# Reordering the instruction lists of a chunked linear-attention stage

**Profiler page.** The page is one execution under the profiler, slowest core; times in us unless marked ns, Lnnn a source line. Parts: engine busy times, 40 slices in busy tenths (PEclk is TensorE's granted clock), DMA queues, the critical chain, the costliest instruction groups (busy, mean ns, idle before and its releaser), DMA issues.

```text
span 861.6 us, 15879 instructions
## 1 busy us (share of the span) xinstructions
PE 691.6 (80%) x4786; PEld 627.3 (73%) x4786; DVE 484.7 (56%) x1165; ACT 405.3 (47%) x747; POOL 274.3 (32%) x315
## 2 busy tenths in 40 slices
PE   1579869796996999268999999889990579999983
PEld 1367757685885888257899889889980579999983
DVE  5463765475664765525558458457436346567661
ACT  6564576457475464025346346346321335445450
POOL 4303103031130313332144444443214432255421
PEclk9687889698896999769999999999995689999997
DMA  8331441424222243135153343353220354455520
GB/s 299 69 110 39 112 144 43 113 75 145 42 75 40 75 136 108 38 114 168 38 175 101 127 173 102 127 177 100 100 74 31 98 182 157 156 189 176 197 85 19
DMA packets 68453, 97.60 MB, mean 113 GB/s; under 512 B 28066, under 2 KB 51116, under 8 KB 68396
## 3 DMA queue, kind: packets, MB, share of 16 engines
q1 hardware_dynamic: 57900, 82.03, 29.5%
q0 software_dynamic: 10496, 14.84, 5.3%
HBM read 86.79 MB, written 21.04 MB: 125 GB/s over the span
## 4 chain that ended last, share of the span: by engine, by line
PE 67%; issue 10%; ACT 9%; DVE 6%; DMA 3%; another core or an unknown queue 2%; POOL 1%; POOLq 0%; SPq 0%; ACTq 0%; DVEq 0%
PE bank L1760 7%; PE bank L1762 7%; PE bank L1761 7%; PE bank L1605 4%; PE bank L1777 4%; PE bank L1622 4%; PE bank L1778 4%; PE bank L1779 4%; PE bank L1591 3%; PE bank L1793 3%; PE bank L1639 3%; PE bank L1795 3%; PE bank L1794 3%; PE bank L1640 2%; PE bank L1552 2%
## 5 line engine op out<-in xcount | busy, mean ns | idle before, releaser
L1760 PE MATMUL bank<-xh,w1h 128*128 128x256 f32 (+3 forms) x384 | 126.9, 331 | 17.6 <-issue 12.1
L925 ACT ACTIVATE hh<-bank 128x256 fp32r<-128x256 f32 (+3 forms) x128 | 57.8, 451 | 153.5 <-PE bank L1762 134.6
L1761 PE MATMUL bank<-xh,w1l 128*128 128x256 f32 (+3 forms) x384 | 124.5, 324 | 0.0
L1762 PE MATMUL bank<-xl,w1h 128*128 128x256 f32 (+3 forms) x384 | 124.2, 324 | 0.0
L1343 DVE SCALAR_TENSOR_TENSOR hl<-bank,hh 128x256 fp32r<-128x256 f32 (+3 forms) x128 | 64.8, 506 | 81.9 <-ACT hh L925 54.9
L607 POOL DMA_INDIRECT out<-yg,idx_o x64 | 66.2, 1034 | 94.8 <-DVE yg L1404 52.0
L1760 PEld LDWEIGHTS bank<-xh,w1h 128*128 128x128 f32 x384 | 75.7, 197 | 23.7 <-issue 21.4
L1761 PEld LDWEIGHTS bank<-xh,w1l 128*128 128x128 f32 x384 | 75.7, 197 | 1.0
L1762 PEld LDWEIGHTS bank<-xl,w1h 128*128 128x128 f32 x384 | 75.6, 197 | 1.1
L1777 PE MATMUL bank<-hh,w2h 128*128 128x384 f32 (+1 forms) x192 | 68.3, 356 | 5.0 <-issue 3.8
L535 POOL TENSOR_TENSOR qk_t<-qk_t,ep 128x384 f32<-128x384 f32 x24 | 24.8, 1034 | 145.8 <-ACT em L737 109.0
(11 more groups left out here) (227 smaller groups left out, 1609.5 us busy)
## 6 DMA issues: line engine op xcount, KB each, us to landing
raw<-in_moe_w SPq DMA_DIRECT2D x32, 1536.0 KB, 7.4
a_t<-in_a SPq DMA_DIRECT2D x24, 384.0 KB, 4.9
qk_t<-in_qk SPq DMA_DIRECT2D x24, 384.0 KB, 3.4
x_a<-ysb SPq DMA_DIRECT2D x24, 196.0 KB, 1.9
vt<-in_v SPq DMA_DIRECT2D x24, 192.0 KB, 3.3
list<-nobody SPq DMA_DIRECT2D x2, 1536.0 KB, 8.2
out<-yg,idx_o POOLq DMA_INDIRECT x64
xg<-x_a,idx_g POOLq DMA_INDIRECT x32
```

Of the source, the lines that this page charges most:

```text
L925: a_.activation(hh[:, f, 0:n], U[f % 3][:, 0:n], ACT.Relu).then_inc(s_hh[m], 1)
L1760: t.matmul(U[f % 3][:, 0:n], wh, xh[:, k_, 0:n], start=k_ == 0, stop=False)
L1761: t.matmul(U[f % 3][:, 0:n], wl, xh[:, k_, 0:n], start=False, stop=False)
L1762: i = t.matmul(U[f % 3][:, 0:n], wh, xl[:, k_, 0:n], start=False, stop=k_ == KC - 1)
```

**Starting point.**

- median of 3 runs: 865.72 us (863.39 to 866.68)
- the profiled execution, its own time: 863.27 us
- its span in the profile: 861.6 us
- TensorE matmul busy: 691.6 us, 80%
- VectorE, ScalarE, GpSimd busy: 56%, 47%, 32%
- attention, by the last state update: 0 to some 351 us

**Reference program.**

```python
# q, k, v, a: batch 4, heads 8, sequence 768, head size 48
scale = np.minimum(mag, 0.999) / (mag + 1e-06)      # mag = |a|
for t in range(S):
    S_re = ar * S_re - ai * S_im + k[t] v[t]^T       # state, 48 x 48 per head
    S_im = ar * S_im + ai * S_re(old)
    y[t] = q[t] S_re
x = y reshaped to (3072, 384)
x = moe(x)     # router by argmax, 8 experts 384 -> 1024 -> 384, relu
x = moe2(x)    # the same with a skip score
```

**Patch.** The instructions are the same; their order in four lists is changed.

- **Chunks 1 to 3, VectorE.** `slopes(c + 2)` in step b = 2 comes ahead of `masked`. `pick` comes behind `state_sum` in every step. `sized(c + 2)` in step b = 3 comes behind `place`, `products`, `masked` and `state_sum`. In step b = 0 `bounded` and `clipped` come behind `masked`.
- **Chunks 1 to 3, ScalarE.** `angles(c + 2)` and `inverse_size(c + 2)` come behind `keys`.
- **Chunk 2.** `sized(2)` behind `products`; `bounded(2)` and `clipped(2)` in step 5; `inverse_size(2)` behind `keys`; `sums(2, 0)` to `sums(2, 2)` one place later in step 5 and `sums(2, 3)` in step 6, with `turns` and `decays` moved along.
- **Start.** ScalarE copies the first q and k between the four `sines`; `products(2)` stands ahead of step 0 and `products(3)` early in step 1; `slopes(1)` comes behind `masked(1)`.

```diff
 # ScalarE, ahead of step 0
-            for b in range(B):
-                sines(0, b, b + 1)
-            for n in range(2):
-                queries(n)
-                keys(n)
+            sines(0, 0, 1)
+            sines(0, 1, 2)
+            queries(0)
+            keys(0)
+            sines(0, 2, 3)
+            queries(1)
+            sines(0, 3, 4)
+            keys(1)
 # ScalarE, step(n)
                 if n == 5:
                     decays(2, 0)
-                    decays(2, 1)
...
-                if n == 4:
-                    inverse_size(2)
                 if n == 5:
-                    decays(2, 2)
+                    decays(2, 1)
...
-                if third and b == 2:
-                    angles(c + 2)
-                if third and b == 3:
-                    inverse_size(c + 2)
                 keys(n + 2)
...
                 if n == 4:
+                    inverse_size(2)
                     log_extra(2)
...
                 if n == 5:
+                    decays(2, 2)
                     decays(2, 3)
...
                 if third and b == 2:
                     square_w(c + 2)
+                    angles(c + 2)
                     exp_table()
                     log_w(c + 2)
                 if third and b == 3:
+                    inverse_size(c + 2)
                     log_extra(c + 2)
 # VectorE, ahead of step 0
-                if b in (1, 2):
+                if b:
                     products(b - 1)
             dve.wait_ge(s_const, 1)
             masked(0)
-            slopes(1)
 # VectorE, step(n)
-                if n == 4:
-                    sized(2)
                 if n == 6:
+                    turns(2, 2)
                     turns(2, 3)
...
-                if third and b == 3:
-                    sized(c + 2)
                 if b == 3:
                     place(c, 0)
...
-                if n > 2:
+                if n and n != 2:
                     products(n + 2)
-                if b == 0 and c and c + 1 < C:
+                if n == 4:
+                    sized(2)
+                if n == 5:
+                    bounded(2)
+                    clipped(2)
+                if third and b == 2:
+                    slopes(c + 2)
+                masked(n + 1)
+                if second and b == 0:
                     bounded(c + 1)
                     clipped(c + 1)
-                masked(n + 1)
+                if n == 0:
+                    slopes(1)
...
-                if n == 5:
-                    turns(2, 0)
+                state_sum(n)
                 if b == 2:
                     pick(c, 0)
                 if b == 0 and c:
                     pick(c - 1, 2)
-                state_sum(n)
-                if n < 3:
+                if third and b == 3:
+                    sized(c + 2)
+                if n == 2:
                     products(n + 2)
...
                 if n == 5:
-                    turns(2, 1)
+                    turns(2, 0)
...
-                if third and b == 2:
-                    slopes(c + 2)
...
                 if n == 5:
-                    turns(2, 2)
+                    turns(2, 1)
 # TensorE, step(n)
-                if n == 5:
-                    sums(2, 0)
+                if n == 6:
+                    sums(2, 3)
                 state(n)
...
                 if n == 5:
-                    sums(2, 1)
+                    sums(2, 0)
...
                 if n == 5:
-                    sums(2, 2)
+                    sums(2, 1)
...
                 if n == 5:
-                    sums(2, 3)
+                    sums(2, 2)
```

**Forecast.** It took two in-order lists beside TensorE, on VectorE and ScalarE, to bound these steps. Terms 3.5 + 6.9 + 22.7 + 2.8 - 0.6 = 35.3 us off 863.3 give 828, 830 as median; range 823 to 844.

**Effect.** Run time went down by 4.4%.

The changed kernel takes 828.19 us (median of 10 runs, 820.14 to 833.51) against 865.88 us: ratio 0.9556, interval 0.9522 to 0.9590, 38 us faster. The slowest of the ten, 833.51, counts as a slow run and is left out of the ratio; the others end at 831.64. 830 was forecast. The profiled execution took 824.25 us, its span is 822.6 us.

A forecast was written before the change was run, and what follows sets the result against it.

The forecast's parts named there:

- Step b = 3: Steps 7, 11, 15: place follows rows directly, state doesn't wait; 9.2 us per step, 22.7 us gained, bounds 14 and 25.
- Step b = 2: Steps 6, 10, 14: scores released earlier, slopes stretched by GpSimd; 1.4 us each in 10 and 14, 2.8 together.
- Step b = 0: Steps 8, 12, 16: masked ahead of bounded and clipped delays the first log sum; cost 0.6 us together.
- 6.9 us kept: Chunk 2's preparation, steps 4 to 6: scores(8) starts at 148.6 instead of 155.6; bounds 4 and 8 us.
- I take 3.5; bounds 1.5 and 4.5: Start: ScalarE's copies move into its gaps and end at 42.6, chunk 1's preparation follows earlier; 3.5 us gained.
- B: Rival, chance 0.22: TensorE's clock stays low, b = 3 steps near 12 us, b = 2 gains nothing; 21.5 us gained, 844.
- C: Rival, chance 0.08: more than summed, b = 3 steps at 8.5 us and slopes free of GpSimd; 43 us gained, 822.
- D: Rival, chance 0.05: a transfer or wait downstream holds compressed chunks to the old pace; 10 us or nothing gained, 855 to 866.
- E: Rival, chance 0.03: slower, slopes ahead of masks waits for a late exponent and holds the scores; 876 at 30 us late.

The follow-up runs named there:

- e6: The full change, but sized ahead of place, products and masked again in step b = 3; 842.48 us, 0.9762 of the kernel before.
- e4: The full change again, unaltered, for a second trace; 830.00 us, 0.9553 of the kernel before.
- e7: The full change, but slopes of chunks 1 to 3 behind pick and state sum again; 823.70 us, 0.9491 of the kernel before.
- e8: The full change, but slopes of chunks 1 to 3 ahead of products in step b = 2; 820.39 us, 0.9505 of the kernel before.
- e9: e8 with bounded and clipped of chunks 3 to 5 ahead of masked again; 819.35 us, 0.9435 of the kernel before.
- e2: The kernel before with only chunk 2's preparation in steps 4 to 6 reordered; 864.05 us, 0.9968 of the kernel before.
- e1: The kernel before with only the start reordered; 857.26 us, 0.9899 of the kernel before.

**Why the prediction was right, and where not.**

The time was forecast at 830 and came at 828; the sum had 35.3 us, the whole measured 37.7. That the total is so close is in part luck: the start and steps b = 2 and b = 3 gave more than their terms, chunk 2 and steps b = 0 gave less.

- **Step b = 3: right.** 22.7 us forecast, 24.9 in the profile. The step takes 8.47 us where I took 9.2, since the clock held; e6 shows that sized behind place does most of it. The clock did fall once, in e4.
- **Step b = 2: right in mechanism, small in size.** Forecast 2.8, read 5.2 us. I took a stretch of 1.4 us for slopes in each step. It was 0.8 in step 10 (2.2 us gained) and nothing in step 14 of the first profile, where GpSimd was held up instead (3.0 us gained). That scores(12) would be released by pick was right. What I did not draw from my own numbers is that slopes didn't have to move there: e7 and e8.
- **Step b = 0: the cost too small.** 0.2 us each forecast, 0.67 read; e9 shows its cause as forecast, the wait of the log sum for clipped.
- **Chunk 2: the step "6.9 us kept" failed.** Step 4 is right (10.1 us for 17.0), so is the new wait (2.70 for 2.7). I had TensorE at full clock behind that wait; in five of the nine traces with steps 4 to 6 reordered and clipped behind products it fell, and step 5 took 18.3 to 19.3 us instead of the 16.6 to 16.7 of the other traces. With the clock held, steps 4 and 5 come out as in the sum. The profile gives 4.5 us, inside the bounds of 4 to 8; e2's time gives 3 (0.4 to 5.2 by its interval), in a kernel whose step 6 is 2.3 us longer than in the full change.
- **Start: the step "I take 3.5; bounds 1.5 and 4.5" failed.** e1 gives 9.9 us, an interval of 5.4 to 12.1. Up to scores(2) it gives 4.8 us on average, past the upper bound: scores(2) starts at 54.1 to 56.0 (mean 54.9) in all ten traces with the start reordered, at 59.5 to 60.0 (mean 59.8) in the three without. I laid the transposes out as the old trace has them, 1.9 us each; in the first profile of the new one they take 1.05 to 1.08 us, and the copies end at 40.3 us instead of the forecast 42.6. From 24 to 45 us, before and after:

```profile
24.00:45.00 21.00, 11.29 (x43) 7.58 (x43) 9.90 (x16) 11.94 (x22) 5.00 (x6) 0.67 0.21 38
```

```profile
24.00:45.00 21.00, 15.62 (x102) 11.68 (x104) 14.68 (x23) 15.64 (x24) 4.69 (x5) 0.84 0.21 39
```

  PEclk is 0.84 for 0.67, and so it is in all ten traces with the new start and all three without. In six of the ten, steps 1 and 2 then ran at 12.8 and 19.4 to 20.8 us, in four at 15.9 to 16.1 and 22.0 to 22.4 like the three old ones. Which of the two comes stays open; it isn't the order alone, since the same kernel shows both, and with three old traces it isn't shown that the old start never has the quicker ones. Those 6 us are the larger part of what the start gave beyond its term.
- **Rivals.** B, the low clock as the rule, did not come; its mechanism did, in one b = 3 step of e4. Of C, the b = 3 steps at 8.5 us came, and slopes clear of GpSimd only in step 14 of the first profile. D and E did not come: between 100 and 300 us no wait of TensorE ends with a transfer, and step 11 runs with a DMA share of 0.93 at 8.48 us.

The rows of step 10 show who held up whom. GpSimd's first multiplication ends at 182.00, 0.93 us after slopes starts at 181.07, and slopes is 0.8 us longer. Slopes ends at 183.63, 1.66 us after the second multiplication starts, and that one is 1.5 us longer. So each lost about what was left of the other engine's instruction when it started, and not a whole one. The Trainium skill (SBUF — State Buffer, "SBUF: two separate sides") says that the port pair which VectorE shares with GpSimd is an exclusive lock: whichever starts first gets it for the whole instruction, and the other blocks. These rows agree, and every stretched one is an instruction with two inputs in SBUF.

**What to carry to other kernels.**

In a list taken in order, look at each long instruction that nobody needs soon and ask which short one stands behind it: one such place, sized ahead of place, costs 21 us in the steps when it is put back (e6), and 12 to 17 of the 38 us by the medians. Price each edit of a reordering alone; the move that opened this one was not needed, and the wait of VectorE ahead of products was the better place for it. A wait of TensorE costs its length and at times more again in clock (4.7 us behind a wait of 1.70 in e4), so close the one that is left even if it is short. And take a second trace of the kernel before: one profile of it was lucky by 3 us in a single step.

**What the runs showed of the hardware that I had not expected.**

- A TensorE wait of 1.70 us was followed by full clock in the first profile (step 11: 8.48 us) and by PEclk 0.61 in e4 (step 15: 13.18 us), in one and the same kernel. One such step is 4.7 us of the 11.5 by which the kernel's runs differ (820.14 to 831.64).
- Steps 1 and 2 of one kernel took 12.8 + 19.5 us in one execution and 15.9 + 22.4 us in another, 6 us apart, with nothing different in its lists.
- Two instructions with two SBUF inputs each, one on VectorE and one on GpSimd, hold each other up by turns: in step 10 the first multiplication held up slopes (2.56 us for 1.75), and slopes the second multiplication (2.51 for 0.99). Where the two start 0.02 us apart, in step 14 of the first profile, only GpSimd's was longer (2.64 for 1.0 us).
